# Adding the two halves of the attention values on GpSimd instead of VectorE

## What was changed

For the half heads 0 to 27 ScalarE copies all 128 rows of the bank: for an even head into `xf`, for an odd one into the new `pv_odd`. DMAs on SyncE's queue, three for each half of a head pair, put the other halves beside them: rows 64 to 127 of the even head into rows 0 to 63 of `pv_other`, rows 64 to 127 of the odd head into `xf` and its rows 0 to 63 into `pv_other`. GpSimd then adds `pv_other` to `xf` once for both heads. TensorE waits for ScalarE's copy alone before it fills the bank again. The last four half heads go as before. Apart from that, VectorE does its last add one wait earlier in the first FFN's second tile, TensorE takes the first output tile's banks in the order 0, 1, 3, 2, and the first block's outputs are evicted ahead of tile 18 and not in it.

```diff
     WARM = 7
+    SUM_LAG = 2
     WIDE = 2
...
         pv_part = sb(attn_mem, "pv_part", [P, HALF])
+        pv_odd = [sb(attn_mem, f"pv_odd{i}", [P, HALF]) for i in range(2)]
+        pv_other = [sb(attn_mem, f"pv_other{i}", [P, HALF]) for i in range(2)]
         zt = sb(attn_mem, "zt", [2 * T, P])
...
         part_done, x_hi_done = sem("part_done"), sem("x_hi_done")
+        swap_in, sum_done = [sem(f"swap_in{i}") for i in range(2)], sem("sum_done")
...
         FREE_BANK = HALVES - 4
+        SWAP_AT = {HT * (hh + 2): hh for hh in range(FREE_BANK)}
+        SUM_AT = {2 * T * p + HT * (half + 4) + SUM_LAG: (p, half) for p in range(PAIRS - 1) for half in range(2)}
...
-        EVICT_AT = {NF * j + NF + 2: j for j in range(2 * NB - 1)}
+        EVICT_AT = {NF * j + NF + 2: j for j in range(1, 2 * NB - 1)}
+        FIRST_EVICT = NF + 2
...
             spread(2)
+            def swap_rows(hh):
+
+                s, half = divmod(hh, 2)
+                part, odd, other = xf[2 * (s // 2 % 2) + half], pv_odd[half], pv_other[half]
+                sp.wait_ge(part_done, hh + 1)
+                if s % 2 == 0:
+                    if s > 0:
+                        sp.wait_ge(sum_done, s - 2 + half + 1)
+                    sp.dma_start(other[0:D, :], part[D:2 * D, :]).then_inc(swap_in[half], 16)
+                else:
+                    sp.wait_ge(swap_in[half], 16 * (3 * (s // 2) + 1))
+                    sp.dma_start(part[D:2 * D, :], odd[D:2 * D, :]).then_inc(swap_in[half], 16)
+                    sp.dma_start(other[D:2 * D, :], odd[0:D, :]).then_inc(swap_in[half], 16)
+
             for k in range(TILES):
+                if k in SWAP_AT:
+                    swap_rows(SWAP_AT[k])
                 if k in ROWS_OUT_AT:
...
             rows_in(LAST_PAIR)
-            sp.wait_ge(xf_done, HALVES)
+            sp.wait_ge(xf_done, HALVES - FREE_BANK)
             for c in range(DURING, LATE):
...
                 pool.wait_ge(rz_in, 32 * (pair + 1))
-                pool.wait_ge(xf_done, 4 * pair + 2 + half + 1)
+                if pair < LAST_PAIR:
+                    pool.wait_ge(sum_done, 2 * pair + half + 1)
+                else:
+                    pool.wait_ge(xf_done, 2 + half + 1)
                 pool.tensor_tensor(part[:, :], part[:, :], rz[:, half * HALF:half * HALF + HALF],
                                    ALU.mult).then_inc(norm_done, 1)
+
+            def sum_rows(pair, half):
+                part = xf[2 * (pair % 2) + half]
+                pool.wait_ge(swap_in[half], 16 * 3 * (pair + 1))
+                pool.tensor_tensor(part[:, :], part[:, :], pv_other[half][:, :], ALU.add).then_inc(sum_done, 1)
...
                     scale_q((k + 18) // T)
+                if k in SUM_AT:
+                    sum_rows(*SUM_AT[k])
                 if k in NORMALISE_AT:
...
+            def values_out(hh):
+
+                act.wait_ge(pv_done, hh + 1)
+                s, half = divmod(hh, 2)
+                if s % 2 == 0:
+                    if s >= 4:
+                        act.wait_ge(x_lo_done, s - 4 + half + 1)
+                    dst = xf[2 * (s // 2 % 2) + half]
+                else:
+                    if s > 1:
+                        act.wait_ge(sum_done, s - 3 + half + 1)
+                    dst = pv_odd[half]
+                act.activation(dst[:, :], pv_ps[:, 0:HALF], ACT.Copy).then_inc(part_done, 1)
+
             def other_half(hh):
...
                 act.wait_ge(pv_done, hh + 1)
-                act.wait_ge(xf_done, hh)
+                if hh > FREE_BANK:
+                    act.wait_ge(xf_done, hh - FREE_BANK)
                 act.activation(pv_part[D * hp:D * hp + D, :], value_bank(hh)[D * (1 - hp):D * (1 - hp) + D, 0:HALF],
...
                 a, b, c, lin, h = f_a[n % 2], f_b[n % 2], f_c[n % 2], f_t[n % 2], h_ps[n % 4]
+                if n == FIRST_EVICT:
+                    evict(0)
                 act.wait_ge(h_done, n + 1)
...
                 r = k % T
+                if k in SWAP_AT:
+                    values_out(SWAP_AT[k])
+                elif k % HT == 0 and k >= T:
+                    other_half(k // HT - 2)
                 if k % HT == 0 and k >= T:
-                    other_half(k // HT - 2)
                     act.wait_ge(pv_done, k // HT - 1)
...
                 dve.wait_ge(part_done, hh + 1)
-                if s % 2 == 0 and s >= 4:
+                if s % 2 == 0:
                     dve.wait_ge(x_lo_done, 2 * (s // 2 - 2) + half + 1)
...
+                if n == FIRST_EVICT:
+                    evict(0)
                 dve.wait_ge(sq_done, 2 * n + 2)
...
+                if n == 1:
+                    add_halves(HALVES - 1)
                 dve.wait_ge(r0_done, n + 1)
...
                                               op0=ALU.add, op1=ALU.mult))
-                if n == 1:
-                    add_halves(HALVES - 1)
                 ffn_link(dve.scalar_tensor_tensor(out=c, in0=a[:, :], scalar=-2.0, in1=c,
...
                 r = k % T
-                if k % HT == 0 and k >= T:
+                if k % HT == 0 and k // HT - 2 >= FREE_BANK:
                     add_halves(k // HT - 2)
...
                         wait_copied(pe, HEADS - 3, RZ)
+                    elif hh == FREE_BANK + 1:
+                        pe.wait_ge(part_done, FREE_BANK)
                     elif hh > FREE_BANK:
-                        pe.wait_ge(xf_done, hh - 1)
+                        pe.wait_ge(xf_done, hh - 1 - FREE_BANK)
                     elif hh > 0:
-                        pe.wait_ge(xf_done, hh)
+                        pe.wait_ge(part_done, hh)
                     else:
...
                 pe.wait_ge(g_lo_done, n + 1)
-                for m in range(OC):
-                    if n == 0 and m == 2:
-                        pe.wait_ge(xf_done, HALVES)
+                for m in (0, 1, 3, 2) if n == 0 else range(OC):
+                    if n == 0 and m >= 2:
+                        pe.wait_ge(xf_done, HALVES - FREE_BANK if m == 2 else HALVES - FREE_BANK - 1)
                     if f == 0 and 0 < block_n <= NB:
```

## The program it belongs to

```python
# attention: B=2, H=8, S=768, D=64, 16 clusters
q_assign = argmax(q_n @ c_n.T); k_assign = argmax(k_n @ c_n.T)   # per head
mask = q_assign[:, None] == k_assign[None, :]
scores = where(mask, q @ k.T / 8, -1e9)
attn = exp(scores - max(scores)); attn /= sum(attn) + 1e-9
x = (attn @ v)                      # heads side by side: 1536 x 512
# FFN 1, d_ff = 2048
h = x @ w_in
P = a0 + a1*h + a2*h**2 + a3*h**3
Q = 1 + |b0|*|h| + |b1|*h**2
x = (P / (Q + 1e-6)) @ w_out
# FFN 2, d_ff = 2048
h = x @ w2_in
out = (h - tanh(h)) @ w2_out
```

## Baseline

| | |
|---|---|
| time, median of 3 runs | 795.15 us (794.38 to 796.43) |
| the profiled execution | 792.97 us, span 791.2 us |
| busy over the span | PE 770.0 us (97%), DVE 517.0 (65%), ACT 490.8 (62%), POOL 271.4 (34%) |
| busy in the 80 us from 120 to 200 us, in attention | PE 77.40, DVE 74.93, ACT 67.84, POOL 37.49 |
| busy in the 20 us from 400 to 420 us, in the first FFN | PE 20.00, DVE 15.12, ACT 14.01, POOL 4.98 |
| granted TensorE clock | 1.0 in every slice |
| chain that ended last, by engine | PE 66%, DVE 25%, ACT 5%, issue 2%, DMA 1% |

### One profiled run, no edit

One profiled execution on the slowest core, in us unless ns is written; L12 is line 12 of the kernel. 1 busy time (PEld: TensorE's weight loads), 2 busy tenths in 40 slices (PEclk: granted clock), 3 DMA queues, 4 the chain that ended last, 5 costly groups with the idle time before them and its releaser, 6 DMA issues.

```text
span 791.2 us, 11256 instructions
## 1 busy us (share of the span) xinstructions
PE 770.0 (97%) x4006; PEld 664.7 (84%) x4006; DVE 517.0 (65%) x808; ACT 490.8 (62%) x936; POOL 271.4 (34%) x301
## 2 busy tenths in 40 slices
PE   7899999999999999999999999999999999999998
PEld 6799999999888788887888888888888888888886
DVE  5899999999989899999787888966211211111111
ACT  4788888888899788878666767776222222222222
POOL 3334444543656341222212222237422222222221
PEclk9999999999999999999999999999999999999999
DMA  8465365555431352000000030134000100010001
GB/s 200 92 173 140 92 165 134 133 130 132 99 91 31 101 160 80 0 1 1 1 0 2 4 103 27 54 103 138 1 0 1 54 0 1 1 53 1 1 1 53
DMA packets 63303, 50.53 MB, mean 64 GB/s; under 512 B 30064, under 2 KB 51472, under 8 KB 63248
## 3 DMA queue, kind: packets, MB, share of 16 engines
q1 hardware_dynamic: 63104, 49.78, 23.5%
q10 hardware_dynamic: 144, 0.03, 0.0%
HBM read 29.40 MB, written 3.19 MB: 41 GB/s over the span
## 4 chain that ended last, share of the span: by engine, by line
PE 66%; DVE 25%; ACT 5%; issue 2%; DMA 1%; SPq 0%; DVEq 0%; ACTq 0%
PE y_ps L1199 28%; PE h_ps L1178 26%; DVE pt_lo L881 5%; DVE nmax L868 5%; PE pv_ps L1132 4%; PE pt_ps L1111 3%; PE s_ps L1100 3%; DVE w_lo L911 2%; DVE f_bc L954 2%; DVE f_t L956 2%; DVE f_a L950 2%; ACT pt_hi L616 2%; DVE f_bc L937 2%; DVE xf L891 1%; DVE f_t L942 1%
## 5 line engine op out<-in xcount | busy, mean ns | idle before, releaser
L557 POOL TENSOR_TENSOR g_lo<-f_t,g_hi 128x512 fp32r<-128x512 f32 x96 | 124.8, 1300 | 369.5 <-ACT g_hi L669 369.5
L995 DVE TENSOR_TENSOR f_t<-h_ps,f_a 128x512 f32<-128x512 f32 x48 | 33.2, 692 | 203.4 <-ACT f_a L753 203.4
L1178 PE MATMUL h_ps<-x_lo,w_hi 128*128 128x512 f32 x384 | 149.6, 390 | 0.0
L1178 PE MATMUL h_ps<-x_hi,w_lo 128*128 128x512 f32 x384 | 149.5, 389 | 0.0
L1178 PE MATMUL h_ps<-x_hi,w_hi 128*128 128x512 f32 x384 | 149.5, 389 | 0.0
L669 ACT ACTIVATE g_hi<-f_t 128x512 fp32r<-128x512 f32 x96 | 60.8, 633 | 140.1 <-PE y_ps L1199 123.3
L881 DVE TENSOR_TENSOR pt_lo<-pt_ps,pt_hi 128x384 fp32r<-128x384 f32 x192 | 99.0, 551 | 17.3 <-ACT pt_hi L616 16.2
L616 ACT ACTIVATE pt_hi<-pt_ps 128x384 fp32r<-128x384 f32 x192 | 83.5, 488 | 26.9 <-PE pt_ps L1111 26.3
L868 DVE TENSOR_REDUCE nmax<-s_ps 128x1 f32<-128x768 f32 x96 | 91.1, 949 | 2.5 <-PE s_ps L1100 2.5
L609 ACT ACTIVATE probs<-s_ps,nmax 128x768 f32<-128x768 f32 x96 | 86.9, 906 | 2.4 <-DVE nmax L868 2.4
L1178 PEld LDWEIGHTS h_ps<-x_lo,w_hi 128*128 128x128 f32 x384 | 72.2, 188 | 15.0
(11 more groups left out here) (138 smaller groups left out, 1477.4 us busy)
## 6 DMA issues: line engine op xcount, KB each, us to landing
w_raw<-in_moe_w_in_dram SPq DMA_DIRECT2D x32, 256.0 KB, 3.0
w_raw<-in_moe_w_out_dram SPq DMA_DIRECT2D x32, 256.0 KB, 3.3
ka<-qk_b SPq DMA_DIRECT2D x32, 192.0 KB, 4.0
raw_qk<-in_q_dram SPq DMA_DIRECT2D x16, 192.0 KB, 3.3
raw_qk<-in_k_dram SPq DMA_DIRECT2D x16, 192.0 KB, 4.0
raw_v<-in_v_dram SPq DMA_DIRECT2D x16, 192.0 KB, 2.7
qa<-qk_b SPq DMA_DIRECT2D x16, 192.0 KB, 4.2
qa<-qk_lo SPq DMA_DIRECT2D x16, 192.0 KB, 4.3
```

Of the source, the lines that this page charges most:

```text
L557: pool.tensor_tensor(g_lo[n % 2][:, :], f_t[n % 2][:, :], g_hi[n % 2][:, :].bitcast(F32), ALU.subtract).then_inc(g_lo_done, 1)
L995: dve.tensor_tensor(f_t[n % 2][:, :], h_ps[n % 4][:, :], f_a[n % 2][:, :], ALU.subtract).then_inc(g_done, 1)
L1178: last = pe.matmul(h_ps[n % 4][:, :], w[f][:, ws], x[:, cols], start=(kt == 0 and i == 0), stop=(kt == KT - 1 and i == 2))
```

## On the chip

New time over old: 0.9944, so faster.

The kernel after takes 789.99 us (median; 789.43 to 791.64), the one before, in the same series, 794.83 us (794.38 to 796.43): a ratio of 0.9944 with a 95% interval of 0.9932 to 0.9956, 4.8 us faster. The forecast was 787.6 us with a range of 783 to 794.5.

What follows compares the result with a forecast made beforehand. Attention was taken as bound by VectorE and TensorE in turn, the FFNs by always-busy TensorE. From 795.15 us, 6 us for attention and 1.5 us for the FFNs were subtracted, giving 787.6 us, range 783 to 794.5.

Steps and rivals of the forecast that it cites:

- ScalarE's copy of 128 rows: In attention, copying 128 partitions where it copied 64, at the same 384 columns, was expected to take the same time.
- GpSimd's sums and the transfers: In attention, 14 sums of about 1.0 us and 42 small DMAs fit GpSimd's idle half, with two tiles of slack.
- The new order in the first FFN: In the FFNs, saves most of TensorE's waits of 1.3 us behind xf and 0.9 us behind x_lo, say 1.5 us.
- TensorE's floor: In attention, 24.8 us for twelve tiles plus about 4.6 for preparing units: 29.4 us a head pair, against 30.8.
- 60% of the 10 us: In attention, at most 10 us over seven pairs can be won; 6 us taken, since part returns as waits.
- The way to the other side: In attention, GpSimd sums and swap DMAs delay one-hot rows or slow VectorE: 8 us or more, near 798; slower 0.11.

## Afterwards

### Why the prediction was right in direction and range, and high in one term

The forecast was 787.6 us, in a range of 783 to 794.5; the kernel took 789.99 us against 794.83 us, so it won 4.8 us where 7.5 were forecast. The range allowed anything from less than 1 us to 12 us of gain, so that the time lies in it says little; the terms say more.

The main cause of the measured gain: VectorE was relieved of 28 adds of 0.55 us, and TensorE no longer waits for them before it fills the values' bank again. It shows in two runs. With an add of the same size put back on VectorE that nobody waits for, the kernel took 792.33 us instead of 789.99; with TensorE waiting for it as well it took 794.79 us, as before the change. Both steps are clear of the intervals. The attention part alone took 791.46 us against 794.42 us, 3.0 us faster, and the FFN part alone 792.76 us, 1.7 us faster. TensorE's waits in the profile give the same split: 2.6 us fewer in attention and 1.7 us fewer in the FFN.

Point by point:

- ScalarE's copy of 128 rows was expected to cost what 64 rows cost. It does: 490 ns against 486.
- GpSimd's sums and the transfers were expected to fit into slack. They do, as far as the medians tell: without both the kernel took 789.81 us.
- The new order in the first FFN, with the earlier eviction, was expected to give 1.5 us, most of two waits of 1.3 and 0.9 us. It gave 1.7 us alone. With only the eviction put back the kernel took 791.26 us, so the eviction was probably most of it.
- TensorE's floor was estimated at 29.4 us for a head pair, against 30.9 us in the kernel before. With ScalarE's copies of the normalised rows one tile later a pair took 29.8 us, so most of the room that the estimate gave was there; whether 29.4 us can be reached no run shows.
- The term that was mis-sized is the next one: that 60% of the 10 us between that floor and the pace before would be won, 6 us. It was 3.0 us. The 60% was a general discount for freed time that returns as waits, worked out from no row, and return it did: VectorE's wait for `pt_hi` went from 12.5 to 25.7 us. Of TensorE's 5.0 us of waits for the add, 2.4 us came back as other waits of TensorE. In the middle pairs one particular chain shows the return. ScalarE takes its work in program order and had the copy of the normalised rows ahead of the next `pt_hi`; the copy waited for GpSimd's normalisation, and that stood behind three one-hot operations and then, for 0.4 us, waited for the transfer of the inverse sums. Before the change the path from one `pt_hi` to the `pt_lo` some 8 us later ran over VectorE's work and the add and took 8.22 us; afterwards the path over GpSimd took 8.53 us, and VectorE was idle for 1.55 us at its end. With the copies one tile later that chain was gone, and a pair took 29.8 us where it had taken 30.5 to 30.8.
- The way to the other side was that the sums and transfers would slow VectorE's operations or delay the one-hot rows. For VectorE's large operations it did not come about: `pt_lo` took 551 ns before and after, `nmax` 949 and 947. TensorE's waits for the one-hot rows did appear, but with 1.0 us in all. The 798 us given for that case doesn't follow from its own numbers: 8 us on 787.6 give 795.6.

What stays open: the attention part gave 3.0 us, but putting back load and wait cost 4.8. The adds put back were 1.4 us longer in all than the old ones, in the one execution with a trace; the rest, about 0.4 us, is within the spread. So the two runs show that load and wait each cost time, but not how the 3.0 us divide between them. And the copies one tile later shorten the loop from the first to the last row maximum in both of their profiled executions, to 232.1 and 233.7 us against 236.5, but the kernel with them took 788.8 us in one series and 790.02 us in another. They are shown to shorten the loop, not to beat the changed kernel. The fastest median of all was that of the copies one tile later with two ScalarE copies of half a bank in place of the transfers, 788.18 us, from five executions; that isn't a sure margin either.

### What to carry to other kernels

When an engine that is 94% busy is relieved, look for the chain that ran just under it: what the other engines have, in their program order, ahead of the operation that it waits for. Here a copy that could wait a tile stood in front of one that could not. Moving it took 0.7 to 1 us off a pair, more than the 0 to 0.4 us that the change itself had taken off the middle pairs, yet the whole kernel showed no sure gain from it: a shorter loop in a trace still has to come out in the median. To find whether a removed operation counted by its time or by who waited for it, put back an idle one first and then one with the wait, and with its inputs in the same memories as the old one's.

### What the runs showed of the hardware

One of VectorE's smallest operations has the widest spread of those looked at: a tensor_scalar on 12 elements a partition, SBUF to SBUF.

```profile
L874 DVE TENSOR_SCALAR rsum_e<-rsum x8: 161/774/780, 50.0 to 259.2; 128x12 f32<-128x12 f32 x8
```

That is the kernel before. The two that no GpSimd operation overlapped took 0.16 us. The other six ended within 0.05 us of the end of a GpSimd operation that had begun before them, as the one at 142.55 us, which took 0.78 us and ended with GpSimd's first `x_lo` of 128x384; so the median of 774 ns is mostly waiting. In one execution of the kernel after with ScalarE's copies of the normalised rows one tile later:

```profile
L927 DVE TENSOR_SCALAR rsum_e<-rsum x8: 161/294/2286, 52.2 to 257.0; 128x12 f32<-128x12 f32 x8
```

The worst case met a GpSimd subtraction of 128x1024 and took 2.29 us, 2.1 more than alone. `pt_lo`, a tensor_tensor with one input in PSUM, never took more than 560 ns in these traces. The adds of 64x384 that two experiments put back on VectorE, tensor_tensors with both inputs in SBUF, took 0.55 us as a rule, and longer in only three of the 56 that these two traces have: 1.18, 1.27 and 1.39 us. Each of the three had begun 0.04 to 0.26 us after a GpSimd tensor_tensor of 128x384 and ended 0.41 or 0.42 us after the end of that. But 26 of them began 0.2 to 0.4 us after the start of a GpSimd tensor_scalar on 96 elements a partition (0.54 us), also SBUF to SBUF, and kept their 0.55 us. And once such an add began first, by 0.11 us: it took 0.55 us, and GpSimd's tensor_tensor of 128x384 took 1.33 us and not 1.01.

The Trainium skill, SBUF — State Buffer, section "Who interferes with whom", says that only the pair of ports that VectorE and GpSimd share makes them contend, as an exclusive lock: a tensor_scalar in a 2-port mode waits for the whole of a GpSimd instruction that was issued first, a tensor_tensor with two SBUF inputs contends with a GpSimd instruction that reads SBUF, and an instruction with at most one SBUF input outside the 2-port modes does not contend. This case's traces agree in the first (up to 2.29 us; they do not show the mode) and in the last (no more than 0.56 us). For two SBUF inputs they agree beside GpSimd's tensor_tensors (up to 1.39 us), but the 26 adds beside its short tensor_scalar show no wait.
